# Recurrent stage: inputs made up to three chunks ahead, outputs by blocks of 32 features

### What is the reference?

```python
def _attn_ref(r, k, v, w, u):                 # B, H, S, D = 4, 8, 768, 48
    state = np.zeros((B, H, D, D))
    for t in range(S):
        cur = np.einsum('bhd,bhe->bhde', u[None] * kt, vt)
        y[:, :, t] = np.einsum('bhd,bhde->bhe', rt, state + cur)
        state = w[None, :, :, None] * state + np.einsum('bhd,bhe->bhde', kt, vt)

def _moe_ref(x, domain_probs, w1, w2):        # 4 experts, all of them for every token
    out += p[:, e:e + 1] * (np.maximum(x @ w1[e], 0.0) @ w2[e])

def _moe2_ref(x, w_gate, w1, w2):             # 8 experts, each token to one, 384 tokens each
    out[mask] = np.maximum(x[mask] @ w1[e], 0.0) @ w2[e]
```

### What was edited?

What it does, in the recurrent stage alone:

- Own is made earlier: `prep_own` and `sum_own` run for chunk c + 3 in place of c + 2, and DVE's order becomes ks(c + 2), rs(c + 2), masks(c + 1), st_sum(c), own(c + 3), low part(c). At the start three sums of own stand ahead of the first masks. POOL's order becomes ruk(c + 3), kp(c + 2), st(c + 1).
- `att`, `rs` and `own` get three buffers and `rkv` six slots. `rs` and `diagonals` wait for outputs one chunk older.
- PE writes the outputs in 12 blocks of 32 features, block k into partitions 32 * (k % 4) of the bank, in the layout of `xs`. Each pair of heads covers three blocks; the middle one holds 16 features of each head. ACT makes two copies of v for it, each half zero (`v_mid`, `middles`). So there are 12 + 4 own matmuls and 12 state matmuls, all of 32 columns.
- ACT and DVE write high and low parts (3 x 128 elements a partition where it was 4 x 128) into `xs` directly. The moves, `y_parts`, `x_in` and the waits for it go, and the two matmuls that zeroed the output banks.
- SP loads chunks 1 and 2 ahead of wg and p_raw; later loads wait for `a_rs` and for older outputs. ACT now waits for `c_in` and `a_set` too.
- `st` is stored without gaps; `tock` is written by a memset.

```diff
@@ -136,29 +136,28 @@
...
-        y_parts = new("y_parts", [P, 2, 2, PAIRS, HALF], fp32r)
-        yh, yl = y_parts[:, 0], y_parts[:, 1]
-        rk = new("rk", [P, SLOTS, 2, TB])
+        rkv = new("rkv", [P, NC, 3, DM])
...
-        rkv = new("rkv", [P, SLOTS, 3, DM])
+        rk = new("rk", [P, SLOTS, 2, TB])
...
-        att = new("att", [P, 2, 2, PAIRS, CH])
...
+        att = new("att", [P, SLOTS, 2, PAIRS, CH])
+        v_mid = new("v_mid", [P, SLOTS, PAIRS, 2, 32])
+        ruk = new("ruk", [P, 2, DM])
...
+            for g in range(1, SLOTS):
+                load(rk, rk_t, g, g, a_rk)
+                load(rkv, rkv_tok, g, g, a_in)
             eng.dma_start(wg[:], w_gate).then_inc(c_in, 16)
             eng.dma_start(p_raw[:], probs).then_inc(c_in, 16)
-            for g in range(1, SLOTS):
-                load(rk, rk_t, g, g % SLOTS, a_rk)
-                load(rkv, rkv_tok, g, g % SLOTS, a_in)
...
-            def move(m, moves, half):
...
-                for a, p0, rows, tile, q0 in moves:
-                    to = slice(m * HALF, (m + 1) * HALF) if isinstance(m, int) else bass.ds(m * HALF, HALF)
-                    eng.dma_start(xs[q0:q0 + rows, :, tile, to].bitcast(fp32), y_parts[p0:p0 + rows, :, half, a, :].bitcast(fp32)).then_inc(x_in[half], 16)
...
+            def refill(n, last=False):
                 for c in range(NC):
-                    g = n * SLOTS + c
-                    if not (last and c + 1 + SLOTS >= NC):
-                        eng.wait_ge(a_sc, g + 4)
-                        load(rk, rk_t, g + (1 + SLOTS), (c + 1) % SLOTS, a_rk)
+                    g = n * NC + c
                     if not (last and c + SLOTS >= NC):
-                        eng.wait_ge(a_yp, g + 3)
-                        load(rkv, rkv_tok, g + SLOTS, c % SLOTS, a_in)
-                    third = c % SLOTS
-                    if third == SLOTS - 1:
-                        eng.wait_ge(a_lo, g + 3)
-                        move(n + c // SLOTS, parts[third], c // SLOTS)
-                    elif not (first and c < SLOTS):
-                        move(n + (c // SLOTS - 1), parts[third], (c // SLOTS + 1) % 2)
...
+                        eng.wait_ge(a_rs, g + 1)
+                        load(rk, rk_t, g + SLOTS, c % SLOTS, a_rk)
+                        eng.wait_ge(a_yp, g + 1)
+                        load(rkv, rkv_tok, g + SLOTS, (c + SLOTS) % NC, a_in)
...
             def diagonals(n, c):
 
-                par, g = c % 2, n * SLOTS + c
-                eng.wait_ge(a_cd, g + 1)
+                b, g = c % SLOTS, n * NC + c
+                eng.wait_ge(a_cd, g + 3)
                 eng.wait_ge(a_yp, g + 1)
...
+            def middles(n, c):
+
+                b, g = c % SLOTS, n * NC + c
+                slot, batch = c % NC, n + c // NC
+                eng.wait_ge(a_in[slot], batch * 16 + 16)
+                eng.wait_ge(a_yp, g + 1)
+                v = rkv[:, slot, 2, :].rearrange("p (a f) -> p a f", a=PAIRS)
+                eng.activation(v_mid[:, b, :, 0, 0:16], v[:, :, 32:48], ACT.Copy)
+                eng.activation(v_mid[:, b, :, 1, 16:32], v[:, :, 48:64], ACT.Copy).then_inc(a_vm, 1)
+
+            def high_parts(n, c):
+
+                g = n * NC + c
+                eng.wait_ge(a_yp, g + (1 + SLOTS))
+                to = slice(n * S + c * CH, n * S + (c + 1) * CH) if isinstance(n, int) else bass.ds(n * S + c * CH, CH)
+                eng.activation(xs_hi[:, :, to], ps[:, 4 + c % 2, 0:DM].rearrange("p (k t) -> p k t", k=KC), ACT.Copy).then_inc(a_hi, 1)
+
+            eng.wait_ge(c_in, 16 * 4)
+            eng.wait_ge(a_set, 2)
+            for c in range(2):
+                middles(0, c)
+                diagonals(0, c)
...
             def sequence(n, last=False):
                 for c in range(NC):
-                    half, third = (c // SLOTS) % 2, c % SLOTS
-                    eng.wait_ge(a_yp, n * SLOTS + (c + 3))
-                    if third == 0:
-                        eng.wait_ge(x_in[half], n * (XM // 2) + X0)
-                    eng.activation(yh[0:ROWS, half, :, third * CH:(third + 1) * CH], ps[0:ROWS, 4 + c % 2, :].rearrange("p (a t) -> p a t", a=PAIRS),
-                                   ACT.Copy).then_inc(a_hi, 1)
                     if not (last and c + 2 >= NC):
+                        middles(n, c + 2)
                         diagonals(n, c + 2)
...
+                    high_parts(n, c)
...
             def prep_own(n, c):
-                slot, par, g = c % SLOTS, c % 2, n * SLOTS + c
-                eng.wait_ge(a_in[slot], (n + c // SLOTS) * 16 + 16)
-                eng.wait_ge(a_dg, g + 1)
-                eng.tensor_tensor(ruk[:, par], rkv[:, slot, 0, :], rkv[:, slot, 1, :], ALU.mult).then_inc(a_rr, 1)
+                slot, b, g = c % NC, c % 2, n * NC + c
+                eng.wait_ge(a_in[slot], (n + c // NC) * 16 + 16)
+                eng.wait_ge(a_cd, g + 1)
+                eng.tensor_tensor(ruk[:, b], rkv[:, slot, 0, :], rkv[:, slot, 1, :], ALU.mult).then_inc(a_rr, 1)
                 eng.wait_ge(a_rr, g + 1)
-                eng.tensor_tensor(ruk[:, par], ruk[:, par], u_b[:], ALU.mult).then_inc(a_ru, 1)
+                eng.tensor_tensor(ruk[:, b], ruk[:, b], u_b[:], ALU.mult).then_inc(a_ru, 1)
...
             prep_kp(0, 1)
+            prep_own(0, 2)
...
             def sequence(n, last=False):
-                g0 = n * SLOTS
                 for c in range(NC):
-                    ahead = not (last and c + 2 >= NC)
-                    if ahead:
-                        prep_own(n, c + 2)
+                    g = n * NC + c
+                    if not (last and c + 3 >= NC):
+                        prep_own(n, c + 3)
+                    if not (last and c + 2 >= NC):
+                        prep_kp(n, c + 2)
                     if not (last and c == NC - 1):
 
-                        eng.wait_ge(a_sm, g0 + (c + 2))
-                        eng.wait_ge(a_yp, g0 + (c + 3))
+                        eng.wait_ge(a_sm, g + 2)
+                        eng.wait_ge(a_yp, g + (1 + SLOTS))
                         if c + 1 < NC:
-                            eng.tensor_tensor(state, st_sum_b, w_end_b, ALU.mult).then_inc(a_st, 1)
+                            eng.tensor_tensor(st[:], st_sum[:], w_end[:], ALU.mult).then_inc(a_st, 1)
                         else:
-                            eng.tensor_tensor(state, w_end_b, w_end_b, ALU.subtract).then_inc(a_st, 1)
-                    if ahead:
-                        prep_kp(n, c + 2)
...
-                eng.wait_ge(a_rk[slot], (n + c // SLOTS) * 16 + 16)
+                slot, par, g = c % SLOTS, c % 2, n * NC + c
+                eng.wait_ge(a_rk[slot], (n * (NC // SLOTS) + c // SLOTS) * 16 + 16)
...
+                slot, g = c % SLOTS, n * NC + c
                 eng.wait_ge(a_yp, g + 1)
-                eng.tensor_tensor(flat(rs[:, par]), rk[:, slot, 0, :], flat(pow_r[:]), ALU.mult).then_inc(a_rs, 1)
+                eng.tensor_tensor(flat(rs[:, c % SLOTS]), rk[:, slot, 0, :], flat(pow_r[:]), ALU.mult).then_inc(a_rs, 1)
...
-                eng.tensor_reduce(own[:, par, :], ruk[:, par].rearrange("p (h d) -> p h d", h=H), AX.X, ALU.add).then_inc(a_cd, 1)
+                eng.wait_ge(a_dg, g + 1)
+                eng.tensor_reduce(own[:, c % SLOTS, :], ruk[:, c % 2].rearrange("p (h d) -> p h d", h=H), AX.X, ALU.add).then_inc(a_cd, 1)
...
                 eng.wait_ge(a_sc, g + 3)
-                eng.wait_ge(a_dg, g + 3)
+                eng.wait_ge(a_dg, g + (1 + SLOTS))
                 eng.wait_ge(a_tk, g + 1)
-                eng.tensor_tensor(tock[:], zero_t[:], zero_t[:], ALU.add).then_inc(a_tk, 1)
+                eng.memset(tock[:], 0.0).then_inc(a_tk, 1)
...
+            def low_part_of(n, c):
+                g = n * NC + c
+                eng.wait_ge(a_hi, g + 1)
+                to = slice(n * S + c * CH, n * S + (c + 1) * CH) if isinstance(n, int) else bass.ds(n * S + c * CH, CH)
+                eng.tensor_tensor(xs_lo[:, :, to], ps[:, 4 + c % 2, 0:DM].rearrange("p (k t) -> p k t", k=KC),
+                                  xs_hi[:, :, to].bitcast(fp32), ALU.subtract).then_inc(a_lo, 1)
+
             for c in range(2):
                 prep_ks(0, c)
                 prep_rs(0, c)
+            for c in range(3):
                 sum_own(0, c)
...
             def sequence(n, last=False):
                 for c in range(NC):
-                    par, g = c % 2, n * SLOTS + c
-                    half, third = (c // SLOTS) % 2, c % SLOTS
+                    g = n * NC + c
+                    if not (last and c + 2 >= NC):
+                        prep_ks(n, c + 2)
+                        prep_rs(n, c + 2)
                     if not (last and c + 1 >= NC):
                         masked_scores(n, c + 1)
                     eng.wait_ge(a_kv, g + 3)
                     eng.wait_ge(a_st, g + 1)
```

(81 more changed lines are left out.)

70 lines of the change are left out of this document (29 added, 41 removed).

### What did one profiled run look like?

How to read it: one execution, slowest core, us unless ns; L and a number is a source line. 1 busy time by engine, 2 the same in 40 slices (tenths; PEclk the granted TensorE clock), 3 DMA queues, 4 the chain that set the end, 5 groups by cost and what they waited for, 6 DMA issues and landing times.

```text
span 1427.9 us, 21801 instructions
## 1 busy us (share of the span) xinstructions
PE 1256.5 (88%) x7790; PEld 1129.0 (79%) x7790; DVE 622.7 (44%) x1472; ACT 322.0 (23%) x675; POOL 466.1 (33%) x380
## 2 busy tenths in 40 slices
PE   3667789999999999999999999999459789788886
PEld 2566669999999999999999999999448678677776
DVE  6666652222222222222222256667686665664321
ACT  2434421111111111111111111111022234133352
POOL 4656581000330000700002500000055676568673
PEclk9888899999999999999999999999657888879798
DMA  6676751000110000200000100000132232233220
GB/s 247 186 213 187 202 139 34 0 0 0 36 53 0 0 0 0 77 11 0 0 0 0 44 22 22 22 22 22 60 124 73 77 116 77 72 94 103 85 91 27
DMA packets 35441, 90.63 MB, mean 63 GB/s; under 512 B 4944, under 2 KB 14544, under 8 KB 35280
## 3 DMA queue, kind: packets, MB, share of 16 engines
q1 hardware_dynamic: 31184, 77.62, 17.9%
q0 software_dynamic: 3072, 9.44, 2.0%
q10 hardware_dynamic: 1152, 3.15, 0.6%
HBM read 71.31 MB, written 9.44 MB: 57 GB/s over the span
## 4 chain that ended last, share of the span: by engine, by line
PE 69%; DVE 8%; POOL 6%; issue 3%; ACT 1%; DMA 0%; POOLq 0%; ACTq 0%; DVEq 0%
PE ps L961 22%; PE ps L963 21%; PE ps L962 21%; PE ps L1027 2%; DVE ge L787 2%; DVE onehot L797 2%; POOL out L508 2%; DVE at_least L823 1%; POOL w_lo L513 1%; POOL h_lo L536 1%; POOL xs L524 1%; DVE low L791 1%; POOL xg L519 1%; PE ps L1042 1%; PE ps L919 0%
## 5 line engine op out<-in xcount | busy, mean ns | idle before, releaser
L961 PE MATMUL ps<-w_hi,h_hi 128*128 128x384 f32 x960 | 335.3, 349 | 10.3 <-POOL h_lo L536 10.3
L695 DVE SCALAR_TENSOR_TENSOR h_lo<-ps,h_hi 128x512 fp32r<-128x512 f32 x192 | 132.7, 691 | 474.8 <-ACT h_hi L374 474.6
L963 PE MATMUL ps<-w_hi,h_lo 128*128 128x384 f32 x960 | 330.0, 344 | 0.0
L962 PE MATMUL ps<-w_lo,h_hi 128*128 128x384 f32 x960 | 329.2, 343 | 0.0
L961 PE MATMUL ps<-xs,w_hi 128*128 (+1 forms) x768 | 303.0, 395 | 5.3 <-POOL xs L524 2.1
L963 PE MATMUL ps<-xs,w_lo 128*128 (+1 forms) x768 | 298.0, 388 | 0.0
L962 PE MATMUL ps<-xs,w_hi 128*128 (+1 forms) x768 | 297.8, 388 | 0.0
L374 ACT ACTIVATE h_hi<-ps 128x512 fp32r<-128x512 f32 x192 | 115.2, 600 | 685.3 <-PE ps L963 685.3
L431 POOL TENSOR_TENSOR w_hi<-w_raw,zero_t 128x768 fp32r<-128x768 f32 x32 | 46.9, 1467 | 504.9 <-PE ps L963 504.9
L961 PEld LDWEIGHTS ps<-w_hi,h_hi 128*128 128x128 f32 x960 | 185.6, 193 | 19.4 <-POOL h_lo L536 12.6
L962 PEld LDWEIGHTS ps<-w_lo,h_hi 128*128 128x128 f32 x960 | 186.0, 194 | 6.2
(11 more groups left out here) (155 smaller groups left out, 1188.9 us busy)
## 6 DMA issues: line engine op xcount, KB each, us to landing
w_raw<-experts SPq DMA_DIRECT2D x88, 384.0 KB, 3.0
rkv<-rkv_tok SPq DMA_DIRECT2D x24, 576.0 KB, 4.8
rk<-rk_t SPq DMA_DIRECT2D x24, 512.0 KB, 4.1
xs<-y_parts SPq DMA_DIRECT2D x48, 144.0 KB, 3.5
x_rows<-x_tok SPq DMA_DIRECT2D x6, 768.0 KB, 3.5
w_raw<-experts ACTq DMA_DIRECT2D x8, 384.0 KB, 8.9
xs<-y_parts SPq DMA_DIRECT2D x16, 96.0 KB, 2.5
wg_b<-w_gate_rows SPq DMA_DIRECT2D x1, 1536.0 KB, 6.2
```

The lines of the kernel that those rows point to most:

```text
L695: eng.scalar_tensor_tensor(out=h_lo[:, f % SLOTS, :], in0=ps[:, 4 + f % SLOTS, :], scalar=0.0, in1=h_hi[:, f % SLOTS, :].bitcast(fp32), op ...
L961: eng.matmul(out, a_hi, b_hi_, start=first, stop=False)
L962: eng.matmul(out, a_hi, b_lo_, start=False, stop=False)
L963: return eng.matmul(out, a_lo, b_hi_, start=False, stop=last)
```

### How long did it take before?

| | us |
|---|---|
| median of 3 runs | 1440.43 (1439.92 to 1451.99) |
| profiled execution, its own time | 1429.68 |
| its span, first to last instruction | 1427.9 |

### What did the forecast say?

A loop through VectorE and ScalarE bound the recurrent stage; then VectorE would. 38.4 + 2 + 22 x 5.4 = 159.2 us in place of 191.94 saves 32.7: 1397.0 profiled, plus 10.75, 1408 us; range 1394 to 1426.

### Faster or slower?

Run time went down by 3.3%.

The changed kernel takes 1394.83 us (median; 1393.6 to 1398.73) against 1440.9: 0.967 times as long, 95% interval 0.962 to 0.972, or 41 to 55 us less. The forecast was faster, by 33 us; its range began at 1394, and the measured ratio times the 1440.43 it started from gives 1392.6, just under it (the median itself lies just inside). So the direction was right, and the saving that I forecast was too small by 13 us against the median and by 15 by the ratio.

What follows compares the result with a forecast made beforehand.

Steps and rivals of the forecast that it cites:

- The loop of ScalarE's diagonals: Recurrent stage before the change: rs, own, diagonals, masks, state sum, ks and rs again, 6.60 us; the change opens it.
- B: Rival: TensorE becomes the bound as four narrow column groups overlap no better than two; 6.1 us a chunk, 1423; chance 0.17.
- C: Rival: TensorE's half clock stays for about half of the chunks; mean period 6.5 us, 1432 us; chance 0.08.
- D: Rival: 32-column output matmuls on TensorE do not overlap; 132 ns a record, period 9.8 us, 1505 us; chance 0.09.
- A: Main case: VectorE is the recurrent stage's fullest engine; period 5.0 to 5.8 us, 1399 to 1417 us; chance 0.55.
- E: Rival: SBUF turns cost less than taken, TensorE's 4.5 us binds, p_raw not late; 1383 to 1398 us; chance 0.11.
- the period: Time per chunk in the recurrent stage: VectorE's 5.2 us plus 0.2, so 5.4 us, over 22 steps.
- the handing over: An allowance of 0.2 us a chunk added to VectorE's 5.2 us in the recurrent stage.
- the 10.75 us: Median of the runs above the profiled execution; added to the forecast 1397.0 us to give 1407.7.
- The narrow matmuls: TensorE's 32-column output matmuls: 56 records at 36 ns, 2.0 us a chunk, plus 0.3 for the last to drain.
- The start: Up to the first state sum: 33.5 us in place of 29.36 from three own sums; with p_raw 4.9 later, 38.4.
- two periods ahead: Chunk loads on DMA: 2.8 us a chunk at some 400 GB/s, issued that far ahead, so not a bound.

Runs made afterwards that it cites:

- the run with PSUM: The changed kernel with the powers for rs copied once into free PSUM bank 7, so rs reads one SBUF tile and one PSUM tile: 1387.5 us, ratio 0.960.

### Why was the prediction right, and where it was wrong?

**The direction and the bound** were right. The loop of ScalarE's diagonals went, VectorE became the fullest engine (98%), the granted clock read 1.00 (2.4 GHz), and the high part held VectorE's low part up for 3.5 us in all, 0.67 of it in the second step and the rest in the last two chunks. Rivals B, C and D did not happen. The ordinary step, 4.77 us, is shorter than A's range of 5.0 to 5.8: as E says, the turns cost less than taken, though it is VectorE that binds and not TensorE, and p_raw was late.

**The term that was mis-sized is the period:** 5.4 forecast, 4.77 in the steady state. Of the 0.63, 0.4 is ks, 0.2 the handing over that isn't there, and under 0.1 the masks. I had taken 1.10 for ks from a chunk in which it met a product at its start. In the new order it comes behind the low part and meets st near its end: st runs 102.31 to 103.31, ks is issued at 103.06, 0.72 long from start to start. The taking of turns held (the run with PSUM shows it: rs 1.49 to 0.67; the ends in the earlier trace rows lie 0.55 and 0.85 us behind one another, 0.14 under the 0.69 and 0.99 of the operations alone, so the agreement was to 0.14 us and not to 0.1), but the two engines, each in a fixed order, fall into step (20 of the first 21 steps take 4.66 to 4.78 us), and then each wait depends on where they meet. 22 x 0.63 is 13.9 us. The last step took only 2.19 us, since no ks and rs are left to make, another 2.6, and the slow start of TensorE cost 1.3 us (one step of 6.10) where I had put 2: until 41.5 us scores and summed took 2.08 and 2.02 us, and 1.16 and 1.13 in the next chunk, and VectorE's low part at 45.02 had to wait for the outputs' high part. These are the lengths of groups at the lower clock, though the granted clock of that stretch is given as 1.00. Together 17 us: the 23rd sum came at 141.92, not 159.2. The saving in time, 46 by the medians and 48 by the ratio with an interval of 41 to 55, does not tell 50 from that. Adding the 10.75 us between the profiled execution and the median was right, as that execution was the short one.

**The narrow matmuls** cost less than taken: own group and state group start 0.90 us apart (103.41 and 104.31) for 32 records, 28 ns each, where I took 36 with a bound of 63. It changed nothing, since TensorE was not the bound. The estimate from the Trainium skill (TensorE: Matmul & The Clock Gate, section "Part 3: Packing small matmuls — row/col tiling": three column tiles, 2.38 times) had been 132/2.38 = 55 ns, twice what was measured. It does not test the 2.38: 132/28 is 4.7, more than four groups side by side can give, so the record of 132 ns was too long a base for a record of 32 columns.

**The start** was right: first state sum 38.4 forecast, 38.60 measured. The late p_raw was put at 4.9 and took 5.6 (TensorE begins at 20.95 in place of 15.31), and the run with the loads behind it gave 5.7 back.

**The mechanism was right as a loop and wrong in its parts.** The first words of that part were that own is summed a chunk earlier, and that this opens the loop. It does not: alone it is 59 us slower, and the changed kernel without it takes 2 us more (within the measurement). What opens the loop is the order (6.80 to 4.86 us a chunk with the new layout, 7.39 to 6.15 with the old one): behind own come low part, ks and rs, 2.6 us, and the diagonals' 2.45 us lie beside them, with own two ahead or three. I had seen the third buffer of rs but not that the order leans on it; this is read from the waits in the code, as no run has the new order with two buffers. And the loads, "two periods ahead", were costed at nothing for a reason that I did not state: the six slots. Where three chunks ahead meet three slots, they are the bound, at 8.96 us a chunk.

### What carries over to other kernels?

When a wait is hidden by making something earlier, count the slots of every input that it reads: a distance of three chunks with three slots put the load into the loop here, 10 us a chunk in place of 7.4, and two chunks with three slots did not (5.06). Look first whether the same instructions in another order cover the wait, and which buffer that order asks for. VectorE with two operands in SBUF and GpSimd took turns here; one operand in a free PSUM bank (one copy at the start) took one operation out of the turns and was worth 7 to 10 us.

### What did the hardware show that was not expected?

GpSimd's kp, issued at 118.17 while VectorE was still at its low part, waited for ks and for rs, both issued after it, and took 2.34 us where it takes 1.0 alone; neither of the two took longer for it (0.68 each). The chunk before is alike (kp at 112.88, 2.34 us). So the instruction whose row starts first does not always have the first turn.

And the order of matmuls with the same work changes their rate by about two: 25 ns a record with the four column groups in turn, 56 ns with three matmuls of one group in a row (state outputs alone; 27 and 49 ns over all outputs).
